# Scores in banks of their own and a new order of the first attention, in a fused attention and two-layer MoE kernel

## Chip, cores, metric
One core of one Trainium2 chip. The time is the device time in microseconds (us) of one execution. Times inside the kernel are counted from the first instruction of one profiled execution.

## The reference
Chunked attention, and then two feed-forward stages on its output:

```python
for c in range(S // 32):                      # S = 768, batch 4, heads 8, head_dim 64
    k_full = concat(mem_k, k[c*32-16 : c*32+40])   # 8 memory keys + 56
    a = softmax(q_c @ k_full.T / 8)
    out[c] = a @ concat(mem_v, v[same])
x = out as [3072, 512]
x = (sigmoid(x @ w_gate) * (x @ w_val)) @ w_out            # 512 -> 1536 -> 512
h = x @ w_in                                               # 512 -> 2048
y = (P(h) / (Q(h) + 1e-6)) @ w_out2                        # P, Q: polynomials in h and |h|
```

All inputs are float32. The products of the feed-forward stages are made from high and low parts of each operand (the "splits" below), three products for each.

## The kernel before
The instructions of each engine are written out by hand, engine by engine, with semaphores between them. The tokens are cut into blocks; a unit is one batch entry's 128 tokens with all 8 heads, and each attention stage has eight units (UNITS = 8). There are three attention stages: the first stands alone at the start, the other two are woven into the output products of the first feed-forward stage, which fill TensorE there. The change is in the first stage; units 0 to 7 are its units.

Steps of a unit g, each with its semaphore:
- load_qk(g), load_v(g) (SyncE, L259 to L268): queries 256 KB and keys 368 KB, and values 512 KB, into buffer g % 2. load_qk waits until scores(g-2) are done (scores_done), load_v until the value products of unit g-2 are done (pv_done). SyncE issues all DMAs in program order, so a wait holds back everything behind it.
- scores(g) (TensorE, L1195): 32 small products (64 instructions) into ps_att[g % 2], two banks of ps_h. It waits for queries and keys, and for x_staged of unit g-2, as the bank pair is used by that unit until then.
- softmax(g) (VectorE, L813): a row maximum (L817) and a subtraction into probs (L820), counted in "shifted"; then exp_scores(g) (ScalarE, L453).
- normalize(g) (VectorE, L824): a memset in the first tile, a sum (L835), an addition, a reciprocal and a product (L841).
- turn(g) (TensorE, L1217): 4 transposes into the same ps_att[g % 2]; copy_turned(g) (ScalarE, L458) takes them to SBUF.
- weigh_values(g) (TensorE, L1225): 32 small value products into ps_att[g % 2] again, counted in pv_done; stage_x(g) (ScalarE, L465) copies them out, counted in x_staged.

Between these stand the conversions of the first feed-forward stage: split_w(chain, part) of the weights of chains 0 and 1 (raw weights loaded by load_raw, summed on GpSimd at L441 to L446, split by ScalarE at L494 and VectorE at L878), split_x of the attention's output (L484, L870), and token sums on VectorE (L853 to L865). TensorE has filler products (warm_up, L1240, on ps_y) and four early products of chains 0 and 1 around unit 7. Behind unit 7, last_operands and the first chains follow; from then on the feed-forward stages run, and the change leaves them as they are.

On TensorE the order is, for a pair of units (a, b): scores(a), turn(b-2), weigh_values(b-2), scores(b), turn(a), weigh_values(a), with filler products between; scores(1) stands right behind scores(0). So scores(g+3) stand behind weigh_values(g+1). On SyncE it is:

```python
for g in range(2):
    load_qk(g)
for g in range(2):
    load_v(g)
load_raw(0)
load_qk(2)
for g in range(3, UNITS):
    load_qk(g)
    if g == 3:
        load_raw(1)
    load_v(g - 1)
```

Of the kernel before, what the change touches and what calls it, by code (L numbers as in the profile page):

```python
# [13 lines left out]
P = 128  # L14
# [60 lines left out]
def build(nc, q, k, v, wgv, wo, wb, coef_a, coef_b, y_dram, out):  # L75
    with ExitStack() as ctx:
# [23 lines left out]
        coefs = at("coefs", 227904, [P, 16])  # L100

# [12 lines left out]
        ps_att = [ps_h[:, 0:2, 0:256], ps_h[:, 2:4, 0:256]]  # L114
        probs = [probs_all[:, b, :].rearrange("p (h s k) -> p h s k", h=HP, s=2) for b in range(2)]
        probs_t = [probs_t_all[:, b, :].rearrange("p (h n) -> p h n", h=HP) for b in range(2)]
        row = [row_stats[:, b].rearrange("p (s h) -> p s h", s=2) for b in range(2)]
# [140 lines left out]
        def _(sp):  # L258
# [193 lines left out]
        def _(act):  # L452
# [144 lines left out]
            def attention(first, at):  # L597

                for p in range(UNITS // 2):
                    a, b = first + 2 * p, first + 2 * p + 1  # L600
                    if p:
                        copy_turned(b - 2)
                    exp_scores(a)
                    at(p, 0)
                    if p:
                        stage_x(b - 2)
                        at(p, 3)
# [5 lines left out]
                    at(p, 4)  # L613
# [16 lines left out]
            def at_start(p, place):  # L630
                if (p, place) == (0, 2):
                    split_w(0, 0)
                elif (p, place) == (1, 3):
                    split_w(0, 1)
                    split_w(0, 2)
                elif (p, place) == (1, 4):
                    split_w(0, 3)
                    split_w(1, 0)
                elif (p, place) == (2, 3):
                    split_x(0, B11)  # L640
                    split_w(1, 1)
                elif (p, place) == (2, 4):
                    split_x(0, B21)
                    split_w(1, 2)
                elif (p, place) == (3, 3):
                    split_w(1, 3)
                elif (p, place) == (3, 4):
                    split_x(0, T2, 0)
                    split_x(0, T1, 0)
                    split_x(0, B22, 0)  # L650
                elif (p, place) == (4, 0):
                    split_x(0, T3, 0)
                    split_x(0, T4, 0)
# [4 lines left out]
            attention(0, at_start)  # L658
            last_operands(0, between)

            for s in range(NS - 1):
# [4 lines left out]
                def at_middle(p, place):  # L666
                    if place > 2:
                        return
# [143 lines left out]
        def _(dve):  # L812
            def softmax(g):  # L813
                b = g % 2
                sc = ps_att[b].rearrange("p s (h k) -> p s h k", k=KEYS)
                dve.wait_ge(scores_done, g + 1)
                nc.vector.tensor_reduce(row[b], sc, AX.X, ALU.max).then_inc(max_done, 1)  # L817
                dve.wait_ge(max_done, g + 1)
                wait(dve, turned_done, g - 1)
                nc.vector.tensor_tensor(probs[b].rearrange("p h s k -> p s h k"), sc,  # L820
                                        row[b].unsqueeze(3).to_broadcast([P, 2, HP, KEYS]),
                                        ALU.subtract).then_inc(shifted, 1)
# [200 lines left out]
            def at_start(p, place):  # L1023
                if p == 1:
                    split_w(0, place)
                elif (p, place) == (2, 0):
                    split_w(0, 3)
                elif (p, place) == (2, 1):
                    split_w(1, 0)
                elif (p, place) == (2, 2):  # L1030
                    split_x(0, B11)
                elif (p, place) == (3, 0):
                    split_x(0, B21)
                elif (p, place) == (3, 1):
                    split_w(1, 1)
                    token_sum(0, T1, 0)
                    token_sum(0, T2, 0)
                elif (p, place) == (3, 2):
                    split_w(1, 2)
# [4 lines left out]
            attention(0, at_start)  # L1044
# [149 lines left out]
        def _(pe):  # L1194
            def scores(g):  # L1195
                b, s, n = g % 2, g // UNITS, g % UNITS
                pe.wait_ge(qk_loaded[b], 32 * (g // 2 + 1))
                if n >= 2:
                    pe.wait_ge(x_staged, g - 1)
                elif s and n == 0:  # L1200
                    pe.wait_ge(sig_done, 4 * NQ * s)
                    pe.wait_ge(add_done, 3 * CHAINS * s - 2)
                elif s:
                    pe.wait_ge(add_done, 3 * CHAINS * s)
                    pe.wait_ge(prod_done, 4 * NQ * s)
                pe.sem_inc(pe_ready, 1)
                for h in range(HP):
                    for c in range(CT):
                        window = slice(STEP * chunk_at[c], STEP * chunk_at[c] + KEYS)
                        for e in range(2):  # L1210
                            last = nc.tensor.matmul(  # L1211
                                ps_att[b][CHUNK * c:CHUNK * (c + 1), (e + c) % 2, KEYS * h:KEYS * (h + 1)],
                                q_sb[b][D * e:D * (e + 1), h, CHUNK * c:CHUNK * (c + 1)],
                                k_sb[b][D * e:D * (e + 1), h, window], start=True, stop=True)
# [25 lines left out]
            def warm_up(products):  # L1240
                for _ in range(products):
                    nc.tensor.matmul(ps_y[:, 3, 0:P], ident[:], ident[:], start=True, stop=True)
# [97 lines left out]
            def attention(first, fill):  # L1340


                for p in range(UNITS // 2):
                    a, b = first + 2 * p, first + 2 * p + 1
                    scores(a)
                    if b == 1:
                        scores(b)
# [6 lines left out]
                    if b > 1:  # L1354
                        scores(b)
# [11 lines left out]
            def fill_first(p, place):  # L1367

                if (p, place) == (3, 4):
                    early_product(0, M1)  # L1370
                    early_product(0, M2)
                elif (p, place) == (4, 0):
                    early_product(1, M1)
                elif (p, place) == (4, 1):
                    warm_up(WARM)
                    early_product(1, M2)
                elif place != 2:
                    warm_up(2 * WARM if (p, place) == (0, 1) else WARM)
# [3 lines left out]
            attention(0, fill_first)  # L1382
# [154 lines left out]
```

## Time and profile before

| what | value |
|---|---|
| median of 3 runs | 1166.77 us (1164.51 to 4055.05) |
| the profiled execution | 1164.63 us |
| its span, first to last instruction | 1162.7 us |
| mean granted TensorE clock | 0.999 of full |
| the first attention, until unit 7's value products end | 0 to 52.1 us |

The span is divided over the engines' busy times in the page of the profile. TensorE (PE) is busy nearly throughout; weight loads (PEld) run beside its products. The first 52 us are the first attention with its loads. A float32 product appears as two instructions in the rows, so 64 instructions are 32 products.

### The profile page before, as it was taken

Reading aid. Unit: us, or ns where it says so; the run is one execution under the profiler, and the core shown is the slowest. Engines: PE = TensorE matmul, PEld = TensorE weight load, DVE = VectorE, ACT = ScalarE, POOL = GpSimd, SP = SyncE. Lnnn points to the kernel's source line nnn. Section 1 sums busy time; section 2 is a strip of 40 time slices with the busy share of each in tenths; the row PEclk is TensorE's granted clock in tenths of the full one; section 3 lists DMA queues with packets and bytes.
Section 4 is the critical chain, followed back from the end, with each engine's and each line's share of the span. In section 5 each row is a group of like instructions: output and inputs, shape, how many; then the busy total and the mean of one; then the engine's idle time right before and its main releaser. Section 6 shows DMA issues by size and latency. Waiting matters only on the chain.

```text
span 1162.7 us, 20841 instructions
## 1 busy us (share of the span) xinstructions
PE 1148.9 (99%) x7962; PEld 946.2 (81%) x7962; DVE 924.5 (80%) x1419; ACT 750.8 (65%) x1224; POOL 122.8 (11%) x150
## 2 busy tenths in 40 slices
PE   8899999999999999999999999999999999999998
PEld 7778887778888777888888888888888888888887
DVE  5886767776676777667667998988988988988987
ACT  3565555465555555555556877877877877877875
POOL 2042230012233001223100000000000000000000
PEclk9999999999999999999999999999999999999999
DMA  7411412642141375323137100200200200200100
GB/s 269 156 64 55 162 55 91 218 157 97 56 161 55 98 223 170 109 81 110 46 124 263 49 1 1 73 1 1 73 0 0 72 0 0 72 0 0 37 1 36
DMA packets 40720, 94.05 MB, mean 81 GB/s; under 512 B 4288, under 2 KB 4288, under 8 KB 40640
## 3 DMA queue, kind: packets, MB, share of 16 engines
q1 hardware_dynamic: 40640, 92.95, 24.0%
q8 instruction: 54, 0.88, 0.3%
q14 instruction: 26, 0.21, 0.1%
HBM read 80.35 MB, written 12.58 MB: 80 GB/s over the span
## 4 chain that ended last, share of the span: by engine, by line
PE 93%; DVE 4%; DMA 1%; issue 1%; ACT 0%; SPq 0%; ACTq 0%; DVEq 0%
PE ps_h L1253 9%; PE ps_h L1255 9%; PE ps_h L1260 9%; PE ps_h L1412 7%; PE ps_h L1416 7%; PE ps_h L1411 7%; PE ps_y L1451 7%; PE ps_y L1449 7%; PE ps_y L1455 7%; PE ps_y L1332 5%; PE ps_y L1337 5%; PE ps_y L1333 4%; PE ps_h L1235 2%; PE ps_h L1211 1%; PE ps_y L1321 1%; PE ps_h L1221 1%
## 5 line engine op out<-in xcount | busy, mean ns | idle before, releaser
L1253 PE MATMUL ps_h<-xop,wop 128*128 128x512 f32 x484 | 188.3, 389 | 0.0
L1255 PE MATMUL ps_h<-xop,wop 128*128 128x512 f32 x484 | 188.3, 389 | 0.0
L1412 PE MATMUL ps_h<-x_split,weights 128*128 128x512 f32 x384 | 149.4, 389 | 0.0
L1411 PE MATMUL ps_h<-x_split,weights 128*128 128x512 f32 x384 | 149.4, 389 | 0.0
L1260 PE MATMUL ps_h<-xop,wop 128*128 128x512 f32 x484 | 149.0, 389 | 0.0
L1451 PE MATMUL ps_y<-weights,hid 128*128 128x512 f32 x360 | 140.0, 389 | 0.0
L1449 PE MATMUL ps_y<-weights,hid 128*128 128x512 f32 x360 | 140.0, 389 | 0.0
L757 ACT ACTIVATE tmp<-ps_h 128x512 f32<-128x512 f32 x96 | 57.2, 596 | 92.4 <-PE ps_h L1416 92.4
L878 DVE TENSOR_TENSOR wop<-rawp,wop 128x448 fp32r<-128x448 f32 x144 | 89.8, 652 | 32.1 <-ACT wop L494 32.1
L899 DVE TENSOR_TENSOR x_raw<-ps_h,probs_t 128x512 f32<-128x512 f32 x70 | 48.1, 687 | 79.8 <-PE ps_h L1260 79.5
L1332 PE MATMUL ps_y<-hid,wout 128*128 128x512 f32 x264 | 105.7, 400 | 0.6 <-DVE stage_h L930 0.3
L1253 PEld LDWEIGHTS ps_h<-xop,wop 128*128 128x128 f32 x484 | 90.9, 188 | 18.9
L1260 PEld LDWEIGHTS ps_h<-xop,wop 128*128 128x128 f32 x484 | 90.9, 188 | 18.9
L1255 PEld LDWEIGHTS ps_h<-xop,wop 128*128 128x128 f32 x484 | 90.9, 188 | 18.8
L1333 PE MATMUL ps_y<-hid,wout 128*128 128x512 f32 x264 | 103.0, 390 | 0.0
L1416 PE MATMUL ps_h<-x_split,weights 128*128 128x512 f32 x384 | 102.6, 389 | 0.0
L1455 PE MATMUL ps_y<-weights,hid 128*128 128x512 f32 x360 | 96.2, 389 | 0.0
L1130 DVE TENSOR_TENSOR tmp<-tmp 128x512 f32<-128x512 f32 x96 | 66.1, 689 | 30.8 <-ACT tmp L760 30.7
L535 ACT ACTIVATE hid<-x_raw 128x512 fp32r<-128x512 f32 x72 | 45.4, 630 | 63.4 <-DVE x_raw L913 63.4
L1411 PEld LDWEIGHTS ps_h<-x_split,weights 128*128 128x128 f32 x384 | 72.1, 188 | 15.0
L1416 PEld LDWEIGHTS ps_h<-x_split,weights 128*128 128x128 f32 x384 | 72.1, 188 | 15.0
L1412 PEld LDWEIGHTS ps_h<-x_split,weights 128*128 128x128 f32 x384 | 72.0, 188 | 14.9
(103 smaller groups left out, 2283.9 us busy)
## 6 DMA issues: line engine op xcount, KB each, us to landing
rawp<-wgv_l SPq DMA_DIRECT2D x36, 512.0 KB, 3.8
oraw<-wo_l SPq DMA_DIRECT2D x72, 256.0 KB, 3.9
unit<-v_l SPq DMA_DIRECT2D x24, 512.0 KB, 4.5
unit<-k_l SPq DMA_DIRECT2D x24, 368.0 KB, 4.4
unit<-q_l SPq DMA_DIRECT2D x24, 256.0 KB, 3.4
x_stage<-y_dram SPq DMA_DIRECT2D x6, 1024.0 KB, 5.6
out<-stage SPq DMA_DIRECT2D x24, 256.0 KB, 2.3
braw<-wb_l SPq DMA_DIRECT2D x11, 512.0 KB, 5.8
```

Source lines behind the costliest of these rows:

```text
L878: nc.vector.tensor_tensor(wop[:, c % 2, 1, cols], rawp[:, c % 2, 256 + 448 * i:256 + 448 * (i + 1)], wop[:, c % 2, 0, cols].bitcast(F32), ...
L1253: nc.tensor.matmul(dst, w_h[k], xop[:, m, 0, k, :], start=first and k == 0, stop=False, skip_group_check=True)
L1255: nc.tensor.matmul(dst, w_l[k], xop[:, m, 0, k, :], start=False, stop=False, skip_group_check=True)
L1260: last = nc.tensor.matmul(dst, w_h[k], xop[:, m, 1, k, :], start=False, stop=k == 1, skip_group_check=True)
L1332: nc.tensor.matmul(ps_y[:, m, :], w_at(0, m), h[0], start=f == 0, stop=False)
L1333: nc.tensor.matmul(ps_y[:, m, :], w_at(1, m), h[0], start=False, stop=False)
L1411: nc.tensor.matmul(dst, lhs(c, 0), x_split[:, 0, c, :], start=(c == 0), stop=False)
L1412: nc.tensor.matmul(dst, lhs(c, 1), x_split[:, 0, c, :], start=False, stop=False)
L1416: last = nc.tensor.matmul(dst, lhs(c, 0), x_split[:, 1, c, :], start=False, stop=(c == KT - 1))
L1449: nc.tensor.matmul(ps_y[:, m, :], hid_b(i, 0)[:, P * m:P * (m + 1)], wb_at(i, 1, 0), start=(i == 0), stop=False)
L1451: nc.tensor.matmul(ps_y[:, m, :], hid_b(i, 0)[:, P * m:P * (m + 1)], wb_at(i, 1, 1), start=False, stop=False)
L1455: nc.tensor.matmul(ps_y[:, m, :], hid_b(i, 1)[:, P * m:P * (m + 1)], wb_at(i, 1, 0), start=False, stop=False)
```

## The change
- The first stage's scores get banks of their own: ps_first, the bank pairs 0 and 1, 2 and 3 of ps_y. scores(g) of the first stage waits for "shifted" of unit g-2 in the place of x_staged. Turned probabilities and value products stay in ps_att (ps_h). The filler products go to ps_att.
- Row maxima get a tile of their own, row_maxima, apart from the sums in row_stats.
- The first stage's order is written out on each engine (first_attention). TensorE: scores 0 and 1, then for each g turn(g), scores(g+3) (and scores(2) at g = 0), weigh_values(g), filler. VectorE: softmax 0 and 1, then for each g normalize(g), softmax(g+2), with the splits around them. ScalarE: exp 0 and 1, then for each g copy_turned(g), exp(g+2), stage_x(g), with the splits behind them.
- SyncE: load_qk(2) goes ahead of load_v(1) and load_raw(0); load_raw(1) behind load_qk(4).

```diff
         ps_att = [ps_h[:, 0:2, 0:256], ps_h[:, 2:4, 0:256]]
+        ps_first = [ps_y[:, 0:2, 0:256], ps_y[:, 2:4, 0:256]]
...
-            for g in range(2):
-                load_qk(g)
-            for g in range(2):
-                load_v(g)
+            load_qk(0)
+            load_qk(1)
+            load_v(0)
+            load_qk(2)
+            load_v(1)
             load_raw(0)
-            load_qk(2)
             for g in range(3, UNITS):
                 load_qk(g)
-                if g == 3:
+                if g == 4:
                     load_raw(1)
                 load_v(g - 1)
...
# ScalarE
+            def first_attention():
+                exp_scores(0)
+                exp_scores(1)
+                for g in range(UNITS):
+                    copy_turned(g)
+                    if g + 2 < UNITS:
+                        exp_scores(g + 2)
+                    if g == UNITS - 1:
+                        split_x(0, T3, 0)
+                        split_x(0, T4, 0)
+                    stage_x(g)
+                    if g == 1:
+                        split_w(0, 0)
+                    elif g == 2:
+                        split_w(0, 1)
+                        split_w(0, 2)
+                    elif g == 3:
+                        split_x(0, B11)
+                        split_w(0, 3)
+                        split_w(1, 0)
+                    elif g == 4:
+                        split_x(0, B21)
+                        split_w(1, 1)
+                    elif g == 5:
+                        split_w(1, 2)
+                        split_w(1, 3)
+                    elif g == 6:
+                        split_x(0, T2, 0)
+                        split_x(0, T1, 0)
+                        split_x(0, B22, 0)
...
# VectorE
+                softmax(0)
+                softmax(1)
+                for g in range(UNITS):
+                    normalize(g)
+                    if g == 2:
+                        split_w(0, 0)
+                    elif g == 3:
+                        split_w(0, 1)
+                    elif g == 4:
+                        split_w(0, 3)
+                        split_x(0, B11)
+                    elif g == 5:
+                        split_x(0, B21)
+                    elif g == 6:
+                        token_sum(0, T1, 0)
+                        token_sum(0, T2, 0)
+                        split_w(1, 2)
+                    if g + 2 < UNITS:
+                        softmax(g + 2)
+                    if g == 3:
+                        split_w(0, 2)
+                    elif g == 4:
+                        split_w(1, 0)
+                    elif g == 5:
+                        split_w(1, 1)
...
# TensorE
             def scores(g):
                 b, s, n = g % 2, g // UNITS, g % UNITS
+                dst = (ps_att if s else ps_first)[b]
                 pe.wait_ge(qk_loaded[b], 32 * (g // 2 + 1))
                 if n >= 2:
-                    pe.wait_ge(x_staged, g - 1)
+                    if s:
+                        pe.wait_ge(x_staged, g - 1)
+                    else:
+                        pe.wait_ge(shifted, g - 1)
...
             def turn(g):
                 b = g % 2
                 pe.wait_ge(norm_done, g + 1)
+                if g == UNITS - 1:
+                    pe.wait_ge(x_staged, g - 1)
...
+            def first_attention():
+                scores(0)
+                warm_up(WARM)
+                scores(1)
+                warm_up(1)
+                for g in range(UNITS):
+                    turn(g)
+                    if g == 0:
+                        scores(2)
+                    if g + 3 < UNITS:
+                        scores(g + 3)
+                    elif g == UNITS - 1:
+                        early_product(1, M1)
+                    weigh_values(g)
+                    if g == UNITS - 2:
+                        early_product(0, M1)
+                        early_product(0, M2)
+                    else:
+                        if g:
+                            pe.wait_ge(x_staged, g)
+                        warm_up(WARM, (g + 1) % 2)
+                early_product(1, M2)
```

## Rows read from the trace of the kernel before

**Rows 1.** The page: busy us (share of the span) and instructions of each engine.

```profile
PE 1148.9 (99%) x7962; PEld 946.2 (81%) x7962; DVE 924.5 (80%) x1419; ACT 750.8 (65%) x1224; POOL 122.8 (11%) x150
```

**Rows 2.** Table of stages: length, each engine's busy time, PEclk, DMA share, GB/s.

```profile
15.70:35.85 20.15, 17.76 (x580) 15.61 (x577) 16.62 (x33) 10.69 (x18) 3.22 (x4) 0.96 0.77 235
34.00:36.00 2.00, 1.94 (x65) 1.91 (x66) 1.97 (x4) 0.76 (x2) 0.00 (x0) 0.58 0.86 304
```

**Rows 3.** Timeline of TensorE: start, length (us), line, operation; L1211 scores, L1221 turns.

```profile
7.70 1.17 PE L1211 MATMUL ps_h<-unit 64*32 64x64 f32 x64 [1.77 <-DMA unit<-k_l]
...
14.59 1.14 PE L1235 MATMUL ps_h<-probs_t,unit 64*64 64x32 f32 x64
15.66 0.94 PE L1242 MATMUL ps_y<-ident 128*128 128x128 f32 x6
16.52 0.86 PE L1211 MATMUL ps_h<-unit 64*32 64x64 f32 x64
...
25.24 0.86 PE L1211 MATMUL ps_h<-unit 64*32 64x64 f32 x64
...
34.06 1.77 PE L1235 MATMUL ps_h<-probs_t,unit 64*64 64x32 f32 x64
...
37.33 1.34 PE L1211 MATMUL ps_h<-unit 64*32 64x64 f32 x64
...
43.73 0.66 PE L1221 MATMUL ps_h<-ident,probs 128*128 128x128 f32 x4
...
45.12 1.14 PE L1235 MATMUL ps_h<-probs_t,unit 64*64 64x32 f32 x64
...
49.07 0.60 PE L1221 MATMUL ps_h<-ident,probs 128*128 128x128 f32 x4
...
50.98 1.14 PE L1235 MATMUL ps_h<-probs_t,unit 64*64 64x32 f32 x64
```

**Rows 4.** Timeline of SyncE: start and length of each DMA issue.

```profile
15.78 0.33 SPq L268 DMA_DIRECT2D unit<-v_l  x1
17.41 0.35 SPq L262 DMA_DIRECT2D unit<-q_l  x1
...
32.77 0.33 SPq L262 DMA_DIRECT2D unit<-q_l  x1
33.14 0.43 SPq L263 DMA_DIRECT2D unit<-k_l  x1
```

**Rows 5.** DMA issues from 32.5 to 33.5 us (unit 7); last: us to landing.

```profile
unit<-k_l SPq DMA_DIRECT2D x1, 368.0 KB, 3.2
unit<-q_l SPq DMA_DIRECT2D x1, 256.0 KB, 2.5
```

**Rows 6.** DMA issues from 9.2 to 9.6 us (keys of unit 3).

```profile
unit<-k_l SPq DMA_DIRECT2D x1, 368.0 KB, 6.8
```

**Rows 7.** DMA issues from 41.1 to 41.4 us (values of unit 7).

```profile
unit<-v_l SPq DMA_DIRECT2D x1, 512.0 KB, 3.3
```

**Rows 8.** Timeline of VectorE around units 6 and 7.

```profile
40.07 1.22 DVE L870 TENSOR_TENSOR xop<-x_raw,xop 128x1024 fp32r<-128x1024 f32 x1
...
43.51 0.69 DVE L853 TENSOR_TENSOR x_raw<-x_raw 128x512 f32<-128x512 f32 x1
...
44.84 0.68 DVE L817 TENSOR_REDUCE row_stats<-ps_h 128x8 f32<-128x512 f32 x1
...
46.16 0.61 DVE L878 TENSOR_TENSOR wop<-rawp,wop 128x448 fp32r<-128x448 f32 x1
46.94 0.69 DVE L835 TENSOR_REDUCE row_stats<-probs 128x8 f32<-128x512 f32 x1 [0.17 <-ACT probs L456]
...
48.72 0.69 DVE L861 TENSOR_TENSOR x_raw<-x_raw 128x512 f32<-128x512 f32 x1
```

**Rows 9.** Chain of waits behind unit 7: start, length, what.

```profile
52.95 0.61 DVE x_raw L853
...
61.37 0.50 PE ps_y L1253
```

More of the change, by code:

```diff
@@ L100, in build @@
         coefs = at("coefs", 227904, [P, 16])
+        row_maxima = at("row_maxima", 227968, [P, 2, 8])
         x_split = at("x_split", 0, [P, 2, KT, BLK], F32R)
@@ L114, in build @@
         ps_att = [ps_h[:, 0:2, 0:256], ps_h[:, 2:4, 0:256]]
+        ps_first = [ps_y[:, 0:2, 0:256], ps_y[:, 2:4, 0:256]]
         probs = [probs_all[:, b, :].rearrange("p (h s k) -> p h s k", h=HP, s=2) for b in range(2)]
         probs_t = [probs_t_all[:, b, :].rearrange("p (h n) -> p h n", h=HP) for b in range(2)]
-        row = [row_stats[:, b].rearrange("p (s h) -> p s h", s=2) for b in range(2)]
+        row, row_max = [[x[:, b].rearrange("p (s h) -> p s h", s=2) for b in range(2)] for x in (row_stats, row_maxima)]
         NQC, NKC, NVC = HP * P, CT * HP * KEYS, CT * HP * D
@@ L606, in attention @@
                         stage_x(b - 2)
-                        at(p, 3)
                     copy_turned(a)
@@ L612, in attention @@
                     stage_x(a)
-                    at(p, 4)
                 copy_turned(first + UNITS - 1)
@@ L628, in last_operands @@
                 between(2)
[L630 to L653, printed above, removed]
+            def first_attention():
[28 more added lines that the diff above has]
+                        split_x(0, B22, 0)
             def between(place):
                 return
-            attention(0, at_start)
+            first_attention()
             last_operands(0, between)
@@ L666, in at_middle @@
                 def at_middle(p, place):
-                    if place > 2:
-                        return
                     if p == 0 and place == 0:
@@ L814, in softmax @@
                 b = g % 2
-                sc = ps_att[b].rearrange("p s (h k) -> p s h k", k=KEYS)
+                sc = (ps_first if g < UNITS else ps_att)[b].rearrange("p s (h k) -> p s h k", k=KEYS)
                 dve.wait_ge(scores_done, g + 1)
-                nc.vector.tensor_reduce(row[b], sc, AX.X, ALU.max).then_inc(max_done, 1)
+                nc.vector.tensor_reduce(row_max[b], sc, AX.X, ALU.max).then_inc(max_done, 1)
                 dve.wait_ge(max_done, g + 1)
@@ L820, in softmax @@
                 nc.vector.tensor_tensor(probs[b].rearrange("p h s k -> p s h k"), sc,
-                                        row[b].unsqueeze(3).to_broadcast([P, 2, HP, KEYS]),
+                                        row_max[b].unsqueeze(3).to_broadcast([P, 2, HP, KEYS]),
                                         ALU.subtract).then_inc(shifted, 1)
@@ L1021, in last_operands @@
                 between(2)
[L1023 to L1039, printed above, removed]
+            def first_attention():
[24 more added lines that the diff above has]
+                        split_w(1, 1)
             def between(place):
                 return
-            attention(0, at_start)
+            first_attention()
             last_operands(0, between)
@@ L1211, in scores @@
                             last = nc.tensor.matmul(
-                                ps_att[b][CHUNK * c:CHUNK * (c + 1), (e + c) % 2, KEYS * h:KEYS * (h + 1)],
+                                dst[CHUNK * c:CHUNK * (c + 1), (e + c) % 2, KEYS * h:KEYS * (h + 1)],
                                 q_sb[b][D * e:D * (e + 1), h, CHUNK * c:CHUNK * (c + 1)],
@@ L1238, in weigh_values, with warm_up @@
                 last.then_inc(pv_done, 1)
-            def warm_up(products):
+            def warm_up(products, b=0):
                 for _ in range(products):
-                    nc.tensor.matmul(ps_y[:, 3, 0:P], ident[:], ident[:], start=True, stop=True)
+                    nc.tensor.matmul(ps_att[b][:, 0, 0:P], ident[:], ident[:], start=True, stop=True)
             def product(c, m):
@@ L1345, in attention @@
                     scores(a)
-                    if b == 1:
-                        scores(b)
                     if p:
@@ L1353, in attention @@
                     fill(p, 1)
-                    if b > 1:
-                        scores(b)
+                    scores(b)
                     if p == 0:
@@ L1365, in attention, with first_attention @@
                 fill(UNITS // 2, 1)
[L1367 to L1378, printed above, removed]
+            def first_attention():
+                scores(0)
[19 more added lines that the diff above has]
+                early_product(1, M2)
             pe.wait_ge(ident_done, 2)
             warm_up(2 * WARM)
-            attention(0, fill_first)
+            first_attention()
             for s in range(NS):
```

## The prediction

> **What bounds the kernel now.** I read four views in this order. The page first: TensorE is busy 99% of the span [rows 1], so the time is the sum of its work plus the little in which it waits; whatever delays its first dense stretch is added to the end one for one. The change touches only the first attention (units 0 to 7) and what is woven into it, so only the first 60 us can move. The stage table comes next: between the end of unit 0's value products and those of unit 4, 20.15 us or 5.0 us a unit, VectorE is busy 16.6 us, TensorE 17.8 us (much of it filler) and the DMA engines 77% [rows 2]. No engine is full: the stage is a ring of waits. Then TensorE's timeline: scores, turning and value products of a unit are short (0.86, 0.66 and 1.14 us), and the filler products stand between them [rows 3]. Last the chain of waits: behind unit 7 it runs over VectorE, from the token sum at 52.95 us to the first chain's product at 61.37 us [rows 9]; from there on TensorE hardly waits. So a shift of unit 7's turning (49.07 us) and value products (50.98 us) is a shift of the end.
>
> **The change part by part.**
>
> Own banks for the scores. Scores(g) no longer waits for unit g-2 to be staged, only for its shift; the numbers of matmuls, reduces, exponentials and copies stay. What it removes is the wait of the scores for the staging. VectorE gets both softmaxes of a pair early and in steady state is always two units ahead. By itself this can only bring work forward.
>
> The order written on TensorE. It is now turn(g), scores(g+3), weigh_values(g). Before, scores(g+3) stood two iterations further on, behind weigh_values(g+1). So the value products of unit g now queue behind scores that wait for the keys of unit g+3. This is the wait that the change adds, and its cost hangs on when those keys are asked for.
>
> The order on the DMA queue. SyncE issues in program order: ..., load_qk(g+2), load_v(g+1), load_qk(g+3), load_v(g+2), ... , and load_v(g+1) waits until the value products of unit g-1 are done, because it overwrites their values. The loads of keys behind it wait with it, though their own condition (scores(g+1) done) is met. That closes a ring: value products of g-1 end; SyncE issues values g+1, then queries and keys g+3; these land; scores(g+3) runs; value products of g run; and again. In the kernel before the same queue order costs little, since two more units of work lie between: the values of unit 2 go out at 15.78 us, just behind unit 0's value products (14.59+1.14 = 15.73), queries 4 at 17.41 [rows 4], and scores(4) runs only at 25.24 [rows 3].
>
> One turn of the ring: hand-over to SyncE 0.05 us (15.73 to 15.78). Then the burst of 512 + 256 + 368 KB. The values of unit 7, alone on the queue, took 3.3 us from issue to landing [rows 7]; queries and keys of unit 7 took 2.5 and 3.2 us, issued at 32.77 and 33.14 [rows 4, 5], so keys landed 1.07 us behind queries, 368 KB (377 thousand bytes) in that time, 352 GB/s. With the values ahead: 3.3 + 624 KB (639 thousand bytes) at 352 GB/s = 3.3 + 1.8 = 5.1 us from the first issue to the keys. Below, it can't be under the keys alone behind two issues of 0.37 us: 0.74 + 3.2 = 3.9. Above, keys of unit 3, with much in flight, took 6.8 [rows 6], which gives 7.5; nothing like that is in flight here, so I put 6.0 as the end of the range. I take 5.1. Then two wake-ups of TensorE (0.2 together), scores 0.86 at the full clock (16.52) or 1.34 at the low one (37.33), value products 1.14 or 1.77 (34.06) [rows 3]: mid-way 1.10 and 1.45. Sum 0.05+5.1+0.2+1.10+1.45 = 7.9 us, against 5.0 before. Ends: 0.05+3.9+0.2+0.86+1.14 = 6.2, and 0.05+6.0+0.2+1.34+1.77 = 9.4.
>
> On this the Trainium skill, page DMA: Bandwidth & Descriptors, section on the anatomy of one DMA, gives a fit of about 2.0 us plus bytes over 436 GB/s (for the other descriptor path). By it the burst would be 2.0 + 1.163 MB / 436 GB/s = 4.7 us and the ring 7.5; for queries and keys alone it gives 3.5, and the trace has 33.14+3.2-32.77 = 3.6.
>
> Start of the ring. Value products of unit 0 come behind scores(3), whose keys wait for scores(1) (7.70+1.17 = 8.87 us). Before, those keys were issued in the stretch from 9.2 to 9.6 us and landed 6.8 us later, near 16.1 [rows 6]. Now values 1 and chain 0's weights are behind the keys of unit 2 instead of ahead, but still ahead of unit 3's, and only chain 1's weights (512 KB) are gone from behind them. I take 15.6 (15.1 to 16.1). Plus wake-ups and 0.86+1.14: unit 0's value products end at 17.8 us (before 15.73). The keys of unit 2 come sooner, for nothing: scores(3) ends last.
>
> The ring turns four times (scores 4 to 7, value products 1 to 4): unit 4's value products end at 17.8 + 4x7.9 = 49.4 us.
>
> The rest: units 5 to 7 need no more keys. Filler 0.94 us (15.66), turn(5) to value products 1.39 (43.73 to 45.12), value products 1.14, filler 0.94; then turn(6) to turn(7) as before, 49.07-43.73 = 5.34 us with two early products between [rows 3]. 0.94+1.39+1.14+0.94+5.34 = 9.75, so turn(7) at 59.15. VectorE isn't later: scores 7 ends near 47.9; softmax 1.32, one weight split 0.6, normalize(6) 1.78 [rows 8] give 51.6; the token sums wait for unit 5's staging, near 53.6, take 1.33, then a split and normalize(7): 57.3, under the 59.15. Values 7 are asked for after unit 5's value products, at 52.9, and land by 56.2. So unit 7 shifts by 59.15 - 49.07 = 10.1 us.
>
> Nothing behind it takes this back: token sums, splits and chain sums of the last half stand on VectorE in the same order behind unit 7's staging, 8.4 us of the chain [rows 9]. The filler dropped ahead of the early product of chain 1 (0.94 us) ended in a TensorE wait anyway: nothing. Chain 1's weights are issued behind the keys of unit 4, near 18.7 us rather than 9.75, and first split at g = 3, past 30 us: nothing. The loads behind values 7 (coefficients, output weights, chain 2) go out some 11 us later, as their users do: nothing. The new tile of maxima changes no duration, and in the two later attentions no order: nothing. Filler products fall out and others stay; TensorE is waiting beside them.
>
> The sum against the profiled execution's own 1164.63 us (span 1162.7; the median shown is 1166.77, 2.1 above): 1164.6 + 10.1 = 1174.7, or +0.9%. With the ring at 6.2 us and the start at 17.3: 17.3+24.8+9.75-49.07 = +2.8, 1167.4. At 9.4 and 18.3: 18.3+37.6+9.75-49.07 = +16.6, 1181.2.
>
> **Rivals.**
> (a) The low clock all along. In the trace the granted clock was 0.58 in the stretch from 34 to 36 us [rows 2] of 1: the low level, 1.2 GHz, for most of it; scores and value products in and behind it took 1.34 and 1.77 [rows 3]. In each turn of the ring TensorE would stand 5 us. If it is at the low level in every turn, the ring is 0.05+5.1+0.2+1.34+1.77 = 8.5, and the tail (filler, turns and the first early products at half rate) some 2 us more: 17.8+34+9.75+2-49.07 = +14.5, 1179.1. The Trainium skill, TensorE: Matmul & The Clock Gate, section on HAM oscillation, describes just that, short bursts of products between DMA waits that start cold every time. Against: the filler product runs, and the short bursts cost half only where they are TensorE's.
> (b) The other side, faster: keys never late, the stage bounded by VectorE. From 8.9 us it has 7 softmaxes (1.32: 46.16-44.84), 8 normalizes (1.78: 48.72-46.94, four with a memset, some 0.2 more), 7 weight splits (0.61), 2 operand splits (1.22) and the pair of sums (1.33) [rows 8]: 9.2+14.9+4.3+2.4+1.3 = 32.1, so normalize(7) ends at 41.0 instead of 48.72: -7.7, 1156.9. For it: VectorE is the busiest non-filler engine, at 82% [rows 2], and this is what own banks open. It decides where a burst lands within 1.8 us of its request, so that the ring (2.2 us beside the burst) is under VectorE's 4.0 us a unit; the shortest landing of any such load is 2.5 [rows 5], and of keys 3.2.
> (c) No change: the ring as long as the old stage, 5 to 6 us. It needs a burst under 3.5 us, below the bound from rows; or a queue that doesn't hold the keys back. 1162 to 1167.
> (d) The far bound, keys as late as those of unit 3: ring 0.05+7.5+0.2+1.34+1.77 = 10.9, +22 to +23, 1187.
>
> **How the numbers follow.** The forecast, a ring of 6.2 to 8.4 us, +3 to +12: 0.62. (a) up to 1183: 0.17. (b) 0.08. (c) 0.09. (d) and worse 0.04. Predicted 1175. The range 1163 to 1183 takes in the forecast, (a) and most of (c), and leaves out (b) and (d), 0.15 with the rest. A measurement of this kernel tells 2%, 23 us, from no change. Faster by that needs three times (b): 0.01. Slower by that lies past (d): 0.03. Within: 0.96.
>
> **What would show it.** In the changed kernel's timeline: scores 4 to 7 at about 23, 31, 39 and 47 us, each just behind its keys' landing, and value products right behind them; values g+1, queries and keys g+3 issued in one burst right at the end of unit g-1's value products, and the DMA engines idle between bursts; VectorE's longest wait being for scores; a granted clock under 1 in the stage; unit 7 turned near 59 us; from there to the end the same length as before, 1113 us. It is wrong if the bursts are split, if scores(g+3) doesn't wait for keys, or if the stretch behind unit 7's turning shrinks by what came late.

## The result, and the profile after

The changed kernel is slower: 1190.13 us, median of 6 runs (1186.06 to 1195.6), against 1166.83 us; the ratio is 1.0208 with a 95% interval of 1.0186 to 1.0230, so it is clear that it is slower, and open whether by more than 2%. The forecast was 1175, range 1163 to 1183. The profiled execution took 1195.6 us with a span of 1193.6 us, the longest of the six.

The page's first part for the changed kernel, to read beside [rows 1]:

```profile
PE 1157.8 (97%) x7910; PEld 952.2 (80%) x7910; DVE 926.0 (78%) x1419; ACT 751.1 (63%) x1224; POOL 122.5 (10%) x150
```

VectorE and ScalarE have the same work as before. TensorE has 52 instructions fewer in the records (left-out filler) and is busy 9 us longer, so some of its products ran slower; the rest of the 31 us by which the span grew (1162.7 to 1193.6) is waiting.

The table of stages of the changed kernel: from the end of unit 0's value products to that of unit 4's (first row of [rows 2] for before), and from there to unit 7's turning. Columns as there.

```profile
19.15:60.08 40.93, 23.29 (x554) 20.32 (x553) 15.72 (x31) 10.56 (x18) 2.81 (x4) 0.50 0.37 128
60.08:75.30 15.22, 13.75 (x161) 11.63 (x161) 11.30 (x20) 7.51 (x13) 0.00 (x0) 0.51 0.47 158
```

The same four units took 40.93 us in place of 20.15. The granted clock is 0.50 throughout, 1.2 GHz; VectorE is busy 15.7 us of it, the DMA engines 37%. Before, no engine was full but all were busy; here nothing is.

The chain of waits of the changed kernel over one unit (L271 values, L265 queries, L1231 scores, L1257 value products):

```profile
30.07 0.02 issue
30.09 0.33 SPq L271
30.41 0.04 issue
30.46 0.43 SPq L265
30.89 0.04 issue
30.93 4.22 DMA unit<-k_l
35.16 0.14 issue
35.29 1.17 PE ps_y L1231 x61
36.46 1.43 PE ps_h L1257 x47
37.89 1.25 issue
39.14 0.75 PE ps_h L1257 x17
39.89 0.02 issue
39.91 0.33 SPq L271
```

This is the ring, link for link: values go out as value products end, queries and keys behind them, the keys land, scores run, value products run, and the next values go out at 39.91. It stands four times in the chain. One link wasn't foreseen: a pause of 1.25 us inside the value products, "issue" in the profile, with no wait of the program there. The three pieces of value products and pause (1.43, 1.25, 0.75) are one group of 64 instructions that is broken in two.

The timeline of TensorE in the changed kernel behind the ring (L1243 turns), to set beside 43.73 to 50.98 in [rows 3]:

```profile
60.01 1.65 PE L1264 MATMUL ps_h<-ident 128*128 128x128 f32 x6
61.45 1.06 PE L1243 MATMUL ps_h<-ident,probs 128*128 128x128 f32 x4
...
66.61 1.11 PE L1243 MATMUL ps_h<-ident,probs 128*128 128x128 f32 x4
68.46 1.94 PE L1257 MATMUL ps_h<-probs_t,unit 64*64 64x32 f32 x64 [0.73 <-issue]
70.33 0.79 PE L1275 MATMUL ps_y<-xop,wop 128*128 128x512 f32 x1
...
75.30 0.60 PE L1243 MATMUL ps_h<-ident,probs 128*128 128x128 f32 x4
```

Unit 7 is turned at 75.30 us, 26.2 us later than before. The two early products alone, at half rate, take from 70.33 to 75.30, 5.0 us against some 2.9 (46.19 to 49.07 before). From there the order holds and the shift too. The chain of waits has chain 0's product, at 61.37 in [rows 9], here:

```profile
87.55 0.50 PE ps_y L1275
```

That is 26.2 us later as well. The other 4.7 us of the profiled span come hundreds of us later: 2.0 us in which TensorE waits for the values of the third attention's last unit, a clock dip behind it, and 1.2 us for output weights. The instructions there are the same as before.

### The profile page after: what moved, and what is told of

Same layout as the page of the kernel before. It is cut to its first block, busy times and chain, and to the rows that moved or that the text cites. A ratio compares the mean times of both kernels' runs of the same rounds, so it can differ in the third digit from the quotient of the medians.

```text
span 1193.6 us, 20738 instructions
## 1 busy us (share of the span) xinstructions
PE 1157.8 (97%) x7910; PEld 952.2 (80%) x7910; DVE 926.0 (78%) x1419; ACT 751.1 (63%) x1224; POOL 122.5 (10%) x150
## 4 chain that ended last, share of the span: by engine, by line
PE 91%; DMA 5%; DVE 2%; issue 1%; SPq 1%; ACT 0%; ACTq 0%; DVEq 0%
PE ps_h L1275 9%; PE ps_h L1277 9%; PE ps_h L1282 9%; PE ps_h L1447 7%; PE ps_h L1443 7%; PE ps_h L1442 7%; PE ps_y L1486 7%; PE ps_y L1482 7%; PE ps_y L1480 7%; PE ps_y L1359 4%; PE ps_y L1354 4%; PE ps_y L1355 4%; DMA unit<-k_l 3%; PE ps_h L1257 2%; DMA unit<-v_l 1%; PE ps_y L1343 1%
```

## The experiments

Twelve runs in four groups; each group has runs of the kernel before on the same chip (medians 1166.31 for e1 to e4, 1166.72 for e5 to e8, 1165.63 for e9 to e11, 1166.34 for e12), and every ratio is against those.

### Breaking the ring on TensorE (e1)

```diff
-                    if g + 3 < UNITS:
-                        scores(g + 3)
-                    elif g == UNITS - 1:
+                    if g == UNITS - 1:
                         early_product(1, M1)
                     weigh_values(g)
+                    if g + 3 < UNITS:
+                        scores(g + 3)
```

> The changed kernel with one line moved on TensorE: value products of unit g ahead of scores(g+3). Theory (a ring over the values' end, the loads and the scores ahead of the value products): the ring then spans two units, some 5 us a unit instead of 10, TensorE is kept busy and the clock stays high; the first attention ends at 50 to 55 us and the time is 1160 to 1170. Rival 1 (the low clock is the cause, the order only its occasion): TensorE's short steps stay at 1.2 GHz, 1175 to 1185. Rival 2 (the extra banks or VectorE's new order cost the time): no gain, 1186 to 1192.

Measured: 1175.05 us, ratio 1.0077 (1.0056 to 1.0098), 15 us under the changed kernel: the order on TensorE costs more than half of the loss. But a unit takes 7.4 us, not 5. In TensorE's timeline of e1, two units in a row:

```profile
32.58 1.65 PE L1264 MATMUL ps_h<-ident 128*128 128x128 f32 x6
34.02 1.06 PE L1243 MATMUL ps_h<-ident,probs 128*128 128x128 f32 x4
35.81 1.93 PE L1257 MATMUL ps_h<-probs_t,unit 64*64 64x32 f32 x64 [0.73 <-issue]
37.67 0.87 PE L1231 MATMUL ps_y<-unit 64*32 64x64 f32 x36
39.49 0.67 PE L1231 MATMUL ps_y<-unit 64*32 64x64 f32 x28 [0.95 <-issue]
40.09 1.65 PE L1264 MATMUL ps_h<-ident 128*128 128x128 f32 x6
```

From 10 us on TensorE waits for keys for 0.4 us in all. What stands there is TensorE's own work at the low clock (filler 1.65, value products 1.93), 0.73 us in which ScalarE copies the turned probabilities (its row: 0.60 us from 35.12), and the pause, 0.85 to 1.16 us a unit and now inside the scores. So the theory and the first rival held in part: the ring is broken, and behind it TensorE at 1.2 GHz, with its pauses, is the limit.

### Breaking it on the DMA queue (e2)

```diff
+            load_qk(3)
+            load_qk(4)
+            load_raw(1)
+            for g in range(5, UNITS):
+                load_qk(g)
+                load_v(g - 3)
+            for g in range(UNITS - 3, UNITS):
+                load_v(g)
```

(in place of the loop over load_qk(g) and load_v(g - 1))

> The changed kernel with one edit on the DMA queue: queries and keys of units 4 to 7 are issued ahead of the values that wait for value products (keys g, then values g-3), TensorE as in the change. Theory (the keys are late because they queue behind the wait of the values): scores never wait for keys, the stage is bounded by VectorE at 4.0 to 4.5 us a unit, 1155 to 1163, below the kernel before. Rival 1 (the DMA engines' own speed bounds the stage): 1164 to 1175. Rival 2 (banks or VectorE's order): 1186 to 1192.

Measured: 1172.31 us, ratio 1.0049 (1.0033 to 1.0065), 18 us gained; the figure of 1155 to 1163 was missed. The cause of the late keys is shown: the queue's wait for value products. TensorE waits for keys only once more, 3.93 us for unit 3's, and the clock is 0.67 from 20 to 40 us. The time lies in the range of the first rival, but the DMA engines' own speed isn't what bounds the stage: they are busy 66%, 51% and 21% of the stretches from 20 to 50 us. A pause of 1.98 us inside the value products of unit 1 is left too.

### The ring with a busy TensorE (e3)

```diff
                     if g == 0:
                         scores(2)
+                        warm_up(6, 1)
+                    elif g + 3 < UNITS:
+                        pe.wait_ge(x_staged, g)
+                        warm_up(10, (g + 1) % 2)
```

(and 9 filler products in place of 1 ahead of turn(0))

> The changed kernel with filler products (3.1 us at the full clock) between turn(g) and scores(g+3), and 2.8 us ahead of turn(0), so that TensorE is busy while it waits for keys. The ring stays. Theory (ring of some 8 us at full clock; the other 2 us and the slow tail are the low clock): granted clock near 1, ring 8.0 to 8.7 us, first attention shorter by 12 us, 1176 to 1180. Rival (the ring's length is the loads' and the clock costs nothing beside them): under 3 us gained, 1186 to 1191. If the pause of 1.2 us in every unit's value products is bound to the number of instructions, it moves to another place of the ring and stays 1.2 us.

Measured: 1186.96 us, ratio 1.0176 (1.0147 to 1.0204). The table of stages of e3 for the same four units, at a clock of 0.90:

```profile
20.01:54.88 34.87, 25.41 (x634) 23.85 (x633) 15.72 (x31) 10.57 (x18) 3.27 (x4) 0.90 0.45 151
```

The ring is 8.7 us, as expected, 1.5 us a turn under the changed kernel's. Of these 6.0 us in four turns 2.0 are pauses: 4.45 us of them stood in the changed kernel's ring, 2.46 stand in this one's (0.28 in the filler and 2.18 in the value products). So the clock's part in the ring is some 1 us a turn. The tail stayed slow (clock 0.55 from 60 to 70 us), and a pause of 1.50 us fell ahead of the ring, so the whole gained 3 us and not 12. That gain isn't clear of noise: the intervals of the two ratios overlap.

### The order of the loads at the start (e4)

The changed kernel with the old loop of loads.

> The changed kernel with the DMA order of before (values 1 and chain 0's weights ahead of keys 2, chain 1's weights behind keys 3). Theory: the keys still queue behind values that wait, so the ring stays and the time is that of the changed kernel within 2 us, at most 1 to 2 us more for the later keys 2 and 3: 1188 to 1194. Rival (the new load order is what delays the keys): 1165 to 1175.

Measured: 1189.08 us, ratio 1.0189 (1.0162 to 1.0216). The part of the change that it is named for, keys of unit 2 ahead of values 1 and chain 1's weights later, neither costs nor gives anything that these runs could tell.

### Filler products (e5, e6)

```diff
@@ e5, on top of e2
-                warm_up(1)
+                warm_up(9)
                 for g in range(UNITS):
                     turn(g)
                     if g == 0:
                         scores(2)
+                        warm_up(2 * WARM, 1)
+                    elif g < UNITS - 1:
+                        pe.wait_ge(x_staged, g)
+                        warm_up(WARM, (g + 1) % 2)
@@ e6, on the kernel before
-                elif place != 2:
-                    warm_up(2 * WARM if (p, place) == (0, 1) else WARM)
+                elif (p, place) == (0, 0):
+                    warm_up(1)
+                elif place in (1, 4) and (p, place) != (0, 1):
+                    warm_up(WARM)
```

> The kernel with keys ahead, and filler products put back: 9 instead of 1 ahead of turn(0), 6 behind scores(2), 3 behind each turn up to unit 6. Theory (what is left of the loss, 6 us over the kernel before, is the low clock, and the clock falls since TensorE has less filler before turn(0) and behind the turns): granted clock 0.9 or more from 10 to 60 us, time 1157 to 1163, under the kernel before. Rival (what is left is VectorE's order and the waits for its results): the clock rises, the time stays at 1169 to 1173.

> The kernel before with the filler products left out that the change leaves out: 8 of 9 ahead of turn(0), and the 3 behind each turn. All the rest as before. Theory (filler holds the clock, and the change lost it with them): granted clock near 0.5 in most of 12 to 50 us, the first attention longer by 5 to 12 us, 1171 to 1179. Rival (TensorE's short steps are off the path in the old order): within 2 us of the kernel before, 1164 to 1169.

Measured: e5 1173.63 us, ratio 1.0053 (1.0035 to 1.0071), the same as without filler, 0.6 us above the end of its rival's range; e6 1168.26 us, ratio 1.0018 (0.9998 to 1.0038). In both the rival was the nearer one. In e6 the clock does fall (0.50 from 10 to 20 us, 0.61 from 40 to 50), the profiled execution took 1172.87 us and turned unit 7 at 56.15 us, but the executions spread from 1164.8 to 1175.1 with a median only 1.5 us up, which isn't clear of noise. In the old order the filler is nearly off the path by the median, but not in every execution: the profiled one turned unit 7 7.1 us late, with 4.4 us of pauses in its value products. In e5 the timeline of VectorE shows another limit:

```profile
24.05 0.69 DVE L828 TENSOR_TENSOR probs<-ps_y,row_maxima 128x512 f32<-128x512 f32 x1 [5.88 <-PE ps_h L1245]
```

The subtraction of unit 3 overwrites the probabilities of unit 1, so it waits for turn(1). That stands behind unit 0's value products and these behind scores(3), which start at 16.3 us, behind six filler products at the low clock (13.58 to 16.38) and keys that land at 15.6 (8.49 + 7.1). And 2.50 us of the wait are a pause inside unit 0's value products (18.15 to 20.65).

### Both orders and the filler (e7, e12), and the tail (e10)

e7 is e5 with e1's order on TensorE. e12 is e7 without the filler, that is e1 and e2 together. e10 is e7 with early products moved:

```diff
                     if g == UNITS - 1:
-                        early_product(1, M1)
+                        early_product(0, M2)
                     weigh_values(g)
...
                     if g == UNITS - 2:
                         early_product(0, M1)
-                        early_product(0, M2)
-                    else:
+                    elif g < UNITS - 1:
...
+                early_product(1, M1)
                 early_product(1, M2)
```

> As the kernel with keys ahead and filler, with value products of unit g also ahead of scores(g+3). Theory (the ring is broken by either edit, and scores(3) then no longer holds back unit 0's value products and with them turn(1) and softmax(3)): 1 to 3 us under the kernel with keys ahead and filler, 1155 to 1161. Rival: the same within 1 us.

> Keys ahead on the DMA queue and value products ahead of scores(g+3), as in the kernel that came level with the one before, but with the change's few filler products. Theory (with the ring gone TensorE itself is the limit where its clock is low, so the filler earns its place there): granted clock 0.5 to 0.7 from 12 to 50 us, some 7 us a unit, 1170 to 1174, above the one with filler (1166.0) by 4 us or more. Rival (filler is off the path in every order, as it nearly was in the kernel before): within 2 us of 1166.

> The kernel with keys ahead, value products first and filler, and its tail loosened: only one early product between the value products of unit 6 and turn(7), the next behind turn(7), chain 1's two behind the value products of unit 7. Theory (turn(7) stood 1.7 us behind its normalize there, and VectorE has 0.7 us of wait behind it): turn(7) at 46.9 us, the last half's sums 0.7 us sooner, 1164 to 1166, under the kernel before by 0.5 to 2 us. Rival (TensorE then misses the early products' time): 1166 to 1168.

Measured: e7 1166.0 us, ratio 0.9999 (0.9980 to 1.0017); e12 1177.37 us, 1.0095 (1.0074 to 1.0117); e10 1163.95 us, 0.9984 (0.9972 to 0.9995).

e7 is 7.6 us under e5, more than expected: VectorE's longest wait from 10 us on fell from 5.88 to 2.21 us. Its table of stages:

```profile
20.00:30.00 10.00, 8.61 (x329) 7.86 (x332) 8.86 (x18) 5.33 (x10) 3.67 (x4) 1.00 0.76 258
30.00:40.00 10.00, 8.15 (x286) 7.24 (x279) 8.92 (x17) 6.54 (x11) 0.00 (x0) 1.00 0.55 194
```

VectorE is busy 89%, and the clock is whole: the state that rival (b) of the prediction described. It brings the kernel level with the one before, not under it, though unit 7 is turned at 48.29 us (before 49.07).

e12 says what leaving out the filler costs once the ring is gone: 11 us, where it cost nothing in e5 against e2 and 1.5 us at most in e6. Not all of it is the clock's: e12 has 6.8 us of pauses from 20 to 47 us (2.86, 1.19, 0.95, 1.77), e7 has 0.4, since its other instruction count and its pace put them elsewhere. e12 has the edits of both e1 and e2 and is no faster than e1 and slower than e2 (1.0095 against 1.0077 and 1.0049): without filler the two edits together give nothing over one of them. Its timeline of TensorE has a unit at the low clock, and one of the pauses:

```profile
24.68 0.31 PE L1233 MATMUL ps_y<-unit 64*32 64x64 f32 x6 [2.86 <-issue]
24.92 1.17 PE L1266 MATMUL ps_h<-ident 128*128 128x128 f32 x6
25.88 1.06 PE L1245 MATMUL ps_h<-ident,probs 128*128 128x128 f32 x4
27.67 1.93 PE L1259 MATMUL ps_h<-probs_t,unit 64*64 64x32 f32 x64 [0.73 <-issue]
```

e10 is the best of all: 1.7 us under the kernel before by the medians, with an interval that just leaves out 1. Its median lay at the edge of what was expected; the profiled execution was slower (1168.49 us, with one pause of 3.96 us at 22 us), so it can't show where the gain lies.

### A smaller burst (e8)

```diff
+                if 2 <= g < UNITS:
+                    sp.dma_start(v_raw[b][:, 0:8], v[g // B, g % B][:, 0:8]).then_inc(v_loaded[b], 16)
```

The kernel leaves out all but the first 8 of 1024 columns of the values of units 2 to 7, so its results are wrong; its instructions and waits are those of the changed kernel.

> The changed kernel in which the values of units 2 to 7 are not loaded but for 8 of their 1024 columns, so the first stage's output is made from other units' values; instructions and waits stay. The burst on the ring falls from 1163 to 640 thousand bytes. Theory (keys land behind the values of the same burst): keys are 1.4 us sooner in each of four turns of the ring, 10.2 down to 8.6 to 8.9 us, the time 5 to 6 us under the changed kernel, 1182 to 1185. Rival (the burst is fixed latency): under 1.5 us gained in all. If the pause of 1.2 us in each unit's value products comes from code that is fetched beside the loads, it shrinks.

Measured: 1185.62 us, ratio 1.0159 (1.0133 to 1.0185), 4.5 us under the changed kernel's first median and 5.1 under its second. From the values' issue to the scores' start it took 4.1 to 4.7 us, against 6.5 in turn 1 and 5.2 to 5.5 in turns 2 to 4 of the changed kernel: a mean of 4.3 against 5.7, 1.4 us a turn for 520 thousand bytes. The table of stages from issue to issue, four turns of 9.05 us:

```profile
19.30:55.50 36.20, 23.26 (x553) 20.29 (x553) 15.73 (x31) 10.56 (x18) 2.81 (x4) 0.50 0.27 88
```

Keys behind values is shown as a term, at the expected 1.4 us. A whole turn is only 1.2 us shorter (10.23 to 9.05), as the pauses are 0.2 us longer (1.71, 0.97, 1.44, 1.16 us): the loads' bytes don't make them.

### The pause (e9, e11)

```diff
             pe.wait_ge(ident_done, 2)
-            warm_up(2 * WARM)
+            warm_up(4)
+            tiny(24)       # nc.tensor.matmul(ps_att[0][0:32, 0, 0:64], ident[0:64, 0:32], ident[0:64, 0:64])
```

> The changed kernel with TensorE's program shifted by 44 pairs (weight load and product): 24 products of the scores' small shape (48 pairs, under 1 us) behind the first filler, which is 4 pairs shorter. Waits and order stay. In the changed kernel TensorE pauses 0.9 to 1.3 us once a unit, always 127 pairs behind the last pause, at pairs 58, 47, 36, 25 of the value products of units 1 to 4. Theory (the pause is bound to the place in the program, and shows only where TensorE runs 90 pairs or more to it without a wait, as if the code came too late): with the places at pairs 14 and 3 of the value products and then 56 and 45 of the scores, less than 80 pairs behind the wait for keys, the pauses vanish; the ring falls from 10.2 to about 9.1 us, the time by 4 to 5 us, to 1184 to 1187. Rival (the pause follows the value products or the loads beside them): it stays at 1.1 us in each unit, 1188 to 1192.

> The changed kernel itself once more, beside the shifted one on the same chip: 1188 to 1192, with a pause in the value products of units 1 to 4, at pairs 58, 47, 36 and 25 again, since they are bound to the program. Rival (pauses fall where the loads make them): other places.

Measured: e9 1187.40 us, ratio 1.0183 (1.0167 to 1.0199); e11, the changed kernel again, 1190.76 us, 1.0222 (1.0204 to 1.0240). TensorE's timeline of e11, the parts of value products behind each pause:

```profile
29.43 0.43 PE L1257 MATMUL ps_h<-probs_t,unit 64*64 64x32 f32 x6 [0.34 <-issue]
...
39.15 0.74 PE L1257 MATMUL ps_h<-probs_t,unit 64*64 64x32 f32 x17 [0.70 <-issue]
...
48.88 1.07 PE L1257 MATMUL ps_h<-probs_t,unit 64*64 64x32 f32 x28 [0.88 <-issue]
...
58.60 1.29 PE L1257 MATMUL ps_h<-probs_t,unit 64*64 64x32 f32 x39 [1.18 <-issue]
```

They stand at the same pairs as in the first profile, 58, 47, 36 and 25 of 64, with other lengths. The count from one to the next is 6 + 6 filler + 4 turns + 64 scores + 47 = 127 pairs of weight load and product each time. And of e9:

```profile
37.57 1.17 PE L1231 MATMUL ps_y<-unit 64*32 64x64 f32 x64 [3.64 <-DMA unit<-k_l]
38.67 1.93 PE L1257 MATMUL ps_h<-probs_t,unit 64*64 64x32 f32 x64
40.53 1.65 PE L1264 MATMUL ps_h<-ident 128*128 128x128 f32 x6
```

No pause is left in the ring. Values go out at 22.46, 31.56, 40.66, 49.10 and 57.65 us: 8.8 us a turn, against 10.1 in e11. That gives 5.1 us back, of which the 24 small products took 2.9 at the start (5.2 us in place of the expected 1). So the pause is bound to the place in TensorE's program, and is taken away by moving that place to where TensorE has just waited. The time is 3.4 us under e11's, 0.4 us above the range of the theory, since the small products were dearer.

What TensorE waits for in the pause can be read from the DMA queues. The page of each profile lists a queue that it calls "instruction"; the changed kernel's moves 54 packets of 16 KB on it, no part of the kernel's data:

```profile
q8 instruction: 54, 0.88, 0.3%
```

Asked for stretches of 0.1 us, the trace gives the moment of each packet. In e11, from 46.6 to 46.7 us:

```profile
q8 instruction: 1, 0.02, 59.9%
```

One such packet goes out in each turn of the ring, and the pause ends 2.2 to 2.8 us behind it:

| run | packets at (us) | pause ends at (us) |
|---|---|---|
| changed kernel | 26.8, 36.7, 46.4, 56.5 | 29.60, 39.14, 48.96, 58.79 |
| e11 | 27.2, 36.9, 46.6, 56.4 | 29.43, 39.15, 48.88, 58.60 |
| e8 | 25.5, 34.4, 43.5, 51.9 | 28.17, 36.94, 45.73, 54.19 |
| before | 30.2, 40.9 | 32.43, 43.17 |
| e10, the 3.96 us | 23.7 | 26.13 |

In e9 the packets go out at 21.8, 30.9, 39.4 and 47.5 us, each ahead of TensorE's wait for keys, and TensorE comes to the shifted places some 8 us later, without a pause. So the pause is a wait for TensorE's own instructions: a block of them arrives after its first one is due. That this queue is TensorE's is read from the match of packets and places; no view names its owner. In e10 the packet went out 1.5 us after TensorE had stopped, which makes the 3.96 us.

## Why the prediction was wrong

**The mechanism** was right: the new wait (value products behind scores that wait for keys), the queue that holds the keys back behind values, four turns, nothing regained behind unit 7. e1, e2, e8 and the chain of waits show each part. Whether the change is within 2% of before lies at the edge (1.0208 here, 1.0222 in e11), and the range ended 7 us too low.

**The step that failed is the size of one turn of the ring**, "scores 0.86 at the full clock or 1.34 at the low one, value products 1.14 or 1.77: mid-way 1.10 and 1.45". From the profile after, the mean of four turns: hand-over 0.1, issue to the scores' start 5.7 (forecast 5.1 and the wake-ups), scores 1.10, value products from start to end 3.4. That is 10.2 us against 7.9, or 9.3 us over four turns. 1.95 of the 2.3 us lie in the value products. 1.1 of them are the pause (0.89, 1.25, 1.15 and 1.16 us). 0.5 come from the clock, which was at the low level in every turn and not in half of them (1.93 for an unbroken group, as in e9, against 1.45). The last 0.4 go with the pause too: a group that is broken in two takes 2.2 to 2.3 us without the gap (1.50 + 0.74). The other 0.4 us a turn are the loads, most of it in turn 1: 6.5 us from issue to the scores' start, where chain 1's weights were issued right behind the keys, a change that the prediction put at nothing. In e11 that turn has 6.46 us too, and in e4, where those weights go earlier, 5.41; but turn 2 of e4 has 6.1, so this cause isn't shown. Even the upper end of 9.4 had no pause in it. The profile of before held a warning that wasn't priced: its chain of waits has 1.68 us of "issue" at 30.75 us inside unit 5's scores.

**The tail** was the second term: 9.75 us from unit 4's value products to unit 7's turning, all at the full clock; it took 15.2, at 0.51, with filler, value products and early products at about half rate. In e11 the clock came up near 67 us and not near 75, and unit 7 was turned at 72.22 us, not 75.30, so this term differs from one execution to the next by 3 us and is part of the spread of 1186 to 1196.

**The start**: unit 0's value products ended at 19.15 us, forecast 17.8; scores(3) came at 16.12, near what was worked out (15.6 and the wake-ups), but it and the value products ran at the low clock, 3.0 us together for the 2.0 forecast. 1.3 + 9.3 + 5.5 = 16.1 us, which with the forecast 10.1 makes the measured 26.2.

**The rivals.** (a), the low clock all along, was the case that came in, and was given 0.17. It priced the clock on the ring rightly (8.5 us; 8.8 in e9, without pauses) but allowed 2 us of tail for the 5.5 measured. What spoke for it was in the prediction: TensorE standing for 5 us in each turn. The rows show more: the clock fell before the ring began. It was 1.00 up to 13 us, 0.74 from 13 to 14 and 0.50 from then on, right behind a wait of 2.80 us ahead of turn(0), where the change leaves one filler product of nine; in e3, which has the nine again and six more behind scores(2), it was 1.00 until 30 us. And it stayed at 0.50 over 41 us in which TensorE was busy 57% of the time. The Trainium skill, TensorE: Matmul & The Clock Gate, section on HAM oscillation, describes short bursts of products between DMA waits, each of which starts cold again. The trace agrees in that every burst was cold, with 0.50 over those 41 us; the clock didn't come up in between at all. "Filler products fall out; TensorE is waiting beside them" treated them as cover for nothing. e12 against e7 prices them at 11 us once the ring is gone, pauses included; in the ring itself e3 prices them at 3 us, not clear of noise. (b), bounded by VectorE, needed both orders mended, and then gave 1166, not 1157: what bounds e7 next wasn't tested beyond e10. (c) didn't come. (d) gives nearly the measured time, 1187, by luck: its burst and wake-ups of 7.7 us measured 5.7, and its ring had no pause in it.

**What stays open**: what sets the moment at which a block of instructions is asked for, which decides whether a pause shows and how long it is (0.3 to 4 us); when the clock comes up again in the tail; and what chain 1's weights cost in turn 1.

## What to carry to other kernels

When work is moved ahead on one engine, follow the loads it needs back to their queue: a load whose own condition is met still waits for whatever stands before it there. If the moved work now stands ahead of the very step that frees the queue, the slack is gone and a ring has closed; its period is the sum of all latencies, and each of them, the slow clock and the pauses too, counts once per turn. Price such a ring with the clock that a waiting TensorE is granted, and give filler that a change drops a price of its own: here it lay between nothing and 11 us, depending on what bounded the stage. A stretch of "issue" in the chain of waits of the kernel before is a price too; look whether its place moves onto the new path.

## What the runs showed of the hardware

- TensorE pauses at places bound to its program, 127 pairs of weight load and product apart, for 0.3 to 1.7 us in the rings of the changed kernel and of e8 and up to 3.96 us elsewhere (e10). Each pause of the table above ends 2.2 to 2.8 us behind a packet of 16 KB on the DMA queue that the profile calls "instruction". 520 thousand bytes fewer on the loads beside them didn't shorten them (e8); moving the place behind a wait took them away (e9).
- 24 small products (48 pairs, 64 rows by 32 columns) that all write the same 32 partitions and columns took 5.2 us, 110 ns a pair; the scores' 64 pairs of the same shape, which go round four groups of partitions and two banks, took 1.17 us, 18 ns a pair.
- Two profiled executions of the changed kernel (1195.6 and 1188.05 us) turned unit 7 at 75.30 and 72.22 us: the granted clock came up near 75 us in one and near 67 us in the other.
- The granted clock in the rows can lag behind the durations: in e9 it reads 1.00 from 20 to 22 us, where a group of value products from 20.47 us takes 1.93 us, the length that it has at 0.50. Where the two differ, the durations were used here.
